# Splitting five of eight weight tiles of a first layer during its first third of tokens instead of during the attention

### What is the reference?

```python
# attention with a memory, per head: B, H, S, D = 2, 8, 576, 64
a = softmax(causal(q @ k.T / 8))
x = g * (phi(q) @ M_prev) / (phi(q) @ z_prev) + (1 - g) * (a @ v)     # -> x: 1152 x 512
# first layer: d_model 512, d_ff 2048
h = x @ w_in
x = (maximum(h, 0) + log1p(exp(-abs(h)))) @ w_out
# second layer: 8 experts of d_ff 1024, P balanced by 8 rounds of row and column scaling
out = sum(P[:, e:e+1] * (maximum(x @ w1[e], 0) @ w2[e]) for e in range(8))
```

### Which lines change?

Only the first three tiles of `w1` are now split during the attention's first three pairs. The other five are split in the first third of tokens: ScalarE writes the hi part of tile `s+3` in step `s`, behind the exponential and logarithm of hidden tile `s+2` and ahead of the split of a tile of `w2`; GpSimd writes the five lo parts ahead of its wait for the end of the attention and of its work on token sums. The loads of the weights and the amount of work stay as they were.

```diff
+    W_EARLY = 3
...
+            def split_w1(tile):                                     # GpSimd
+                pool.wait_ge(w1_hi, tile + 1)
+                pool.tensor_tensor(w1l[:, tile, :, :], raw1[:, :, tile * P:(tile + 1) * P],
+                                   w1h[:, tile, :, :].bitcast(F32), ALU.subtract).then_inc(w1_lo, 1)
...
-                    elif what == "weights":
-                        pool.wait_ge(w1_hi, pair + 1)
-                        pool.tensor_tensor(w1l[:, bass.ds(pair, 1), :, :].rearrange("p o k c -> p (o k) c"),
-                                           raw1[:, :, bass.ds(pair * P, P)],
-                                           w1h[:, bass.ds(pair, 1), :, :].rearrange("p o k c -> p (o k) c").bitcast(F32),
-                                           ALU.subtract).then_inc(w1_lo, 1)
+                    elif what == "weights" and pair < W_EARLY:
+                        split_w1(pair)
...
+            for tile in range(W_EARLY, FT):
+                split_w1(tile)
             pool.wait_ge(o_lo, G * NP + G)
             pool.wait_ge(w1_lo, FT)
...
+            def split_w1(tile):                                     # ScalarE
+                act.wait_ge(ld_w1, 16 * tile + 16)
+                copy(w1h[:, tile, :, :], raw1[:, :, tile * P:(tile + 1) * P]).then_inc(w1_hi, 1)
...
-                    elif what == "weights":
-
-                        act.wait_ge(ld_w1, 16 * pair + 16)
-                        copy(w1h[:, bass.ds(pair, 1), :, :].rearrange("p o k c -> p (o k) c"),
-                             raw1[:, :, bass.ds(pair * P, P)]).then_inc(w1_hi, 1)
+                    elif what == "weights" and pair < W_EARLY:
+                        split_w1(pair)
...
                     if not (last and s + LAG >= FT):
                         soft_exp_ln(n + LAG, s + LAG)
+                    if c == 0 and s + W_EARLY < FT:
+                        split_w1(s + W_EARLY)
                     if c == 0 and s + LAG < FT:
                         split_w2(s + LAG)
```

### What does the profiler show before the change?

The page is one execution under the profiler, slowest core; times in us unless marked ns, Lnnn a source line. Parts: engine busy times, 40 slices in busy tenths (PEclk is TensorE's granted clock), DMA queues, the critical chain, the costliest instruction groups (busy, mean ns, idle before and its releaser), DMA issues.

```text
span 1101.4 us, 19943 instructions
## 1 busy us (share of the span) xinstructions
PE 1088.4 (99%) x6752; PEld 991.2 (90%) x6752; DVE 802.6 (73%) x1402; ACT 496.2 (45%) x1127; POOL 515.1 (47%) x546
## 2 busy tenths in 40 slices
PE   7999999999999999999999999999999999999999
PEld 5888999999997899899899898999999998998997
DVE  7999775557778888776767768667676677767664
ACT  5998765667775233433333333233233232333331
POOL 7899682215358425343443525425343353424420
PEclk9999999999999999999999999999999999999999
DMA  5443001011111110210201101110111101102002
GB/s 123 102 109 91 21 1 59 1 65 51 40 39 40 39 58 20 58 58 21 76 19 57 45 32 57 38 57 19 57 57 38 57 19 57 57 19 62 16 2 86
DMA packets 67706, 52.94 MB, mean 48 GB/s; under 512 B 32576, under 2 KB 56384, under 8 KB 67648
## 3 DMA queue, kind: packets, MB, share of 16 engines
q1 hardware_dynamic: 66448, 51.93, 15.7%
q10 hardware_dynamic: 1200, 0.27, 0.1%
HBM read 49.83 MB, written 2.36 MB: 47 GB/s over the span
## 4 chain that ended last, share of the span: by engine, by line
PE 93%; DVE 2%; issue 1%; ACT 1%; POOL 1%; SPq 1%; DMA 0%; POOLq 0%; ACTq 0%; DVEq 0%
PE ps_y L1838 39%; PE ps_h L1838 29%; PE ps_g L1838 14%; PE ps_o L1838 4%; PE ps_p L1883 2%; PE ps_s L1857 2%; PE ps_s L1838 1%; PE ps_y L2124 0%; DVE zl L1275 0%; ACT h_work L1080 0%; PE ps_t L1810 0%; PE ps_t L1822 0%; DVE h L1510 0%; ACT h_work L1078 0%; DMA raw<-in_moe_w_in_dram 0%
## 5 line engine op out<-in xcount | busy, mean ns | idle before, releaser
L771 POOL TENSOR_TENSOR h<-u,p 128x256 f32<-128x256 f32 (+1 forms) x72 | 64.2, 892 | 439.5 <-DVE u L1476 439.5
L1499 DVE SCALAR_TENSOR_TENSOR zl<-h,zh 128x256 fp32r<-128x256 f32 (+1 forms) x256 | 203.7, 813 | 6.6 <-ACT zh L1063 6.6
L1838 PE MATMUL ps_y<-w2c_h,zh 128*128 128x512 f32 x512 | 199.8, 390 | 0.0
L1838 PE MATMUL ps_y<-w2c_l,zh 128*128 128x512 f32 x512 | 199.2, 389 | 0.0
L1838 PE MATMUL ps_y<-w2c_h,zl 128*128 128x512 f32 x512 | 198.9, 388 | 0.0
L1063 ACT ACTIVATE zh<-h 128x256 fp32r<-128x256 f32 (+1 forms) x256 | 106.9, 441 | 134.0 <-POOL h L771 58.9
L865 ACT ACTIVATE s<-ps_h 128x256 f32<-128x256 f32 (+1 forms) x72 | 29.4, 408 | 291.0 <-PE ps_h L1838 291.0
L764 POOL TENSOR_TENSOR w1c_l<-ws,w1c_h 128x1024 fp32r<-128x1024 f32 x36 | 104.8, 2912 | 53.2 <-ACT w1c_h L865 53.2
L1838 PEld LDWEIGHTS ps_y<-w2c_h,zl 128*128 128x128 f32 x512 | 96.1, 188 | 20.1
L1838 PEld LDWEIGHTS ps_y<-w2c_h,zh 128*128 128x128 f32 x512 | 96.2, 188 | 19.0
L1838 PEld LDWEIGHTS ps_y<-w2c_l,zh 128*128 128x128 f32 x512 | 96.2, 188 | 18.4
(11 more groups left out here) (330 smaller groups left out, 3042.3 us busy)
## 6 DMA issues: line engine op xcount, KB each, us to landing
rc<-in_moe_w_dram SPq DMA_DIRECT2D x64, 512.0 KB, 3.6
q_nat<-in_q_dram SPq DMA_DIRECT2D x16, 128.0 KB, 2.5
v_nat<-in_v_dram SPq DMA_DIRECT2D x16, 128.0 KB, 2.4
raw<-in_moe_w_in_dram SPq DMA_DIRECT2D x8, 256.0 KB, 3.3
raw<-in_moe_w_out_dram SPq DMA_DIRECT2D x8, 256.0 KB, 3.5
rc<-in_moe_w_in_dram SPq DMA_DIRECT2D x4, 512.0 KB, 5.6
rc<-in_moe_w_out_dram SPq DMA_DIRECT2D x4, 512.0 KB, 4.2
out_dram<-acc SPq DMA_DIRECT2D x8, 256.0 KB, 2.0
```

The costliest lines, as they stand in the source:

```text
L771: pool.tensor_tensor(h22[:, 0:n], u3[:, 0:n], p5[:, 0:n], ALU.add).then_inc(h22_done, 1)
L1499: dve.scalar_tensor_tensor(out=z_place(u, quarter, 1), in0=rows[:, 0:n], scalar=0.0, in1=z_place(u, quarter, 0).bitcast(F32), op0=ALU.max, ...
L1838: last = pe.matmul(dst, a[x], b[y], start=start and i == 0, stop=stop and i == 2)
```

### How fast was the old version?

| what | before |
|---|---|
| median of 3 runs, us | 1104.39 |
| span of the profiled execution, us | 1101.4 |
| TensorE busy, of the span | 1088.4 us (99%) |
| TensorE busy from 80 to 100 us (attention) | 20.00 of 20 us |
| ScalarE / GpSimd / VectorE busy from 80 to 100 us | 18.08 / 18.32 / 18.85 us |
| TensorE busy from 120 to 140 us (end of the attention) | 19.48 of 20 us |
| TensorE busy from 140 to 160 us (first third) | 20.00 of 20 us |
| ScalarE / GpSimd / VectorE busy from 140 to 160 us | 14.05 / 18.07 / 17.14 us |

### What happened to the run time?

Change in run time: +0.87%.

| | before | after |
|---|---|---|
| median, us | 1104.78 (4 runs, 1104.32 to 1106.63) | 1114.59 (4 runs, 1113.86 to 1115.22) |
| span of the profiled execution, us | 1101.4 | 1111.3 |
| TensorE busy from 140 to 160 us | 20.00 of 20 us | 14.72 of 20 us |
| ScalarE / GpSimd busy from 80 to 100 us | 18.08 / 18.32 us | 17.06 / 17.06 us |

The kernel became 9.8 us slower; the ratio is 1.0087, with a 95% interval of 1.0072 to 1.0101. The median of before moved from 1104.39 to 1104.78 us because a fourth run was taken beside the new kernel.

What follows compares the result with a forecast made beforehand. The prediction took TensorE to bound the kernel before and after; stalls of 2.0 + 4 x 1.5 = 8.0 us, against some 0.4 us at most back from the attention, led to 1112.1 us, range 1109.3 to 1114.3.

Steps and rivals of the forecast that it cites:

- a new link through ScalarE and GpSimd: First third: tile s+3's split waits behind tile s+2's logarithm; 3.57 us of link against 2.08 us of cover once ScalarE is caught up.
- nothing behind would take it up: After the first third: the 8.0 us of stalls stay lost, since TensorE is the chain to the end.
- the stall for each tile: First third, TensorE ahead of moved tiles: 2.0 us for tile 3, 1.5 us for each of tiles 4 to 7.
- TensorE's need: First third: TensorE wanted tile 3's weights at 144.82 us, while they would come at 146.9 us.
- the hand-over from GpSimd to TensorE: First third, end of the link: one of two hand-overs of about 0.05 us in bringing the split weights to TensorE.
- The attention's relief: Attention: the splits that leave were off the path; only the last pair can give back some 0.4 us at most.
- The token sums: GpSimd's sums start some 28 us later, still meeting first use in the second third; VectorE contention may add a little.
- The rival that it named: Lighter attention frees TensorE of short waits, 1 us a pair over five pairs: about 1100 us; faster by over 0.2%: 0.02.

### Why was the prediction right in its cause and too small in its size?

**The main cause.** The kernel loses 9.8 us because the split of the weights of hidden tile s+3 stands on ScalarE behind the logarithm of hidden tile s+2, which waits for TensorE to finish tile s+2; TensorE then has only one output product of 2.08 us to do while ScalarE, and GpSimd behind it, make the weights that it needs next. A loop goes round through three engines every 5.97 us, where TensorE alone needed 4.16 us. With the two calls on ScalarE exchanged, and all else as in the changed kernel, the kernel took 1105.43 us; with four of the tiles moved and each split one step further ahead of its use 1104.76 us; the kernel before took 1104.48 us beside them, and the changed kernel 1114.59 us against 1104.78 us. With only two of the five tiles moved it took 1108.12 us, 3.6 us more than before. These runs show the cause, since they took the link away in two ways and changed its number in a third.

**The direction and the mechanism.** The prediction said that the attention was bound by TensorE and would gain nothing but perhaps in its last pair, that a new link through ScalarE and GpSimd would stall TensorE ahead of tiles 3 to 7, and that nothing behind would take it up. All three held. The link was sized well up to the end of the lo part: 3.52 us from the end of a hidden tile to the end of the lo part (149.46 to 152.98 us), and 3.52 us predicted (1.56 + 0.05 + 0.63 + 1.28).

**The step that was mis-sized: the stall for each tile.** The prediction had 2.0 us for tile 3 and 1.5 us for each of tiles 4 to 7, 8.0 us in all. (Its own figures for tile 3, 146.9 and 144.82 us, differ by 2.08 us and not 2.0; and 3.57 - 2.08 is 1.49 us. The two roundings nearly cancel in the sum: 8.04 us.) Measured were 2.40 and 1.81 us, 9.65 us in all (tile 3: ScalarE's absolute value of it starts at 149.50 us, 2.56 us later than before, of which 0.16 us were there already when the first hidden tile began, at 132.25 against 132.09 us; tiles 4 to 7: 5.97 - 4.16 us each). Two things are missing in the prediction's terms:

- It counted the idle time and took the group behind it for 2.08 us. A group of 12 matmuls that follows another one takes 2.08 us more on the chain, since its first matmul starts while the last one before it is still ending. Behind a gap nothing of it overlaps. The rows of the changed kernel show both parts, 0.25 us from the first to the second matmul, where later ones come every 0.17 us, and 0.33 us for the last one instead of 0.17 us:

```profile
153.12 0.41 PE L1845 MATMUL ps_h<-xh,w1h 128*128 128x384 f32 x1 [1.57 <-POOL w1l L700]
153.37 0.33 PE L1845 MATMUL ps_h<-xl,w1h 128*128 128x384 f32 x1
153.55 0.33 PE L1845 MATMUL ps_h<-xh,w1l 128*128 128x384 f32 x1
...
155.11 0.33 PE L1845 MATMUL ps_h<-xh,w1l 128*128 128x384 f32 x1
```

  That is 0.08 + 0.16 = 0.24 us for each of five gaps, 1.2 us. The 0.16 us is also how much too late the prediction put TensorE's need: it took 144.82 us, the end of the product ahead, where the kernel before had started the hidden tile at 144.66 us:

```profile
144.66 0.33 PE L1838 MATMUL ps_h<-xh,w1h 128*128 128x384 f32 x1
```

  The profile models where a matmul ends, so the split into 1.57 us of idle time and 0.16 us leans on that model. The total doesn't. By starts alone, the first matmul came at 153.12 us instead of 151.38 us (0.17 us behind the last one ahead of it, at 151.21 us), and the second another 0.08 us late: 1.8 us.

  The Trainium skill, "TensorE: Matmul & The Clock Gate", section "Step-by-step: what each phase is for", says why a stream hides this: the drain of one matmul runs under the fill of the next, and an isolated matmul can't hide its own. The 0.16 us in this trace agrees with it in kind. Why the second matmul comes 0.08 us late is not shown.

- It took 0.05 us for the hand-over from GpSimd to TensorE; it was 0.14 us (lo part over at 152.98, first matmul at 153.12 us). That is 0.09 us for each tile, 0.45 us for the five.

**The attention's relief.** The prediction allowed up to 0.4 us of gain in the last pair; its forecast of 1112.1 us lies 0.3 us below 1104.39 + 8.0 = 1112.4 us, and it names nothing else that would take time off. The attention gave nothing back in the stretch where GpSimd had made the lo parts of tiles 3 to 5 (75.7 to 106.8 us). Two starts on TensorE, five pairs apart, first in the kernel before, then in the changed one:

```profile
44.85 0.44 PE L1857 MATMUL ps_s<-kh,qh 64*128 64x384 f32 x2
...
119.43 0.45 PE L1857 MATMUL ps_s<-kh,qh 64*128 64x384 f32 x2
```

```profile
45.08 0.45 PE L1864 MATMUL ps_s<-kh,qh 64*128 64x384 f32 x2
...
119.64 0.44 PE L1864 MATMUL ps_s<-kh,qh 64*128 64x384 f32 x2
```

The distance is 74.58 us before and 74.56 us after. In the last pair, too, at most 0.05 us came back: the lag of 0.21 us at 119.64 us was 0.16 us at the first hidden tile (132.25 against 132.09 us). The lag itself was there by 12.85 us (against 12.62 us), before the first split that the change leaves out. In the six profiled executions, one of each kernel, that instruction started between 12.62 and 13.08 us; why it differs is not shown.

**The sum.** The forecast of 1112.1 us lies 2.5 us below the measured 1114.59 us, and the top of its range, 1114.3 us, 0.3 us below. Of the 2.5 us, 1.65 us are the mis-sized stalls, 0.3 us the gain that was taken off, 0.16 us the lag with which the first hidden tile began, and 0.4 us the time of the kernel before, whose median went from 1104.39 to 1104.78 us. The range was too narrow on the upper side for a sum of five terms of one kind: an error of 0.33 us in the term counts five times.

**The token sums.** The prediction said that GpSimd's token sums, starting 28 us later, would still be ready for their use in the second third. They started 29.4 us later (171.03 against 141.61 us). The kernel before with nothing changed but these sums held back by 25.6 us took 1104.72 us against 1104.48 us: no difference that can be measured.

**The rival that it named.** The prediction named one way to a faster kernel: a lighter attention that gains about 1 us for each of five pairs. That gain isn't there: with four tiles moved and no stall left, the ratio to the kernel before is 0.9999 (0.9989 to 1.0008), and no more than 1.2 us could hide in that interval.

### What carries over to other kernels?

Before work is moved into a loop, write down behind what it waits on its engine and how far ahead of its use it ends: here 3.66 us of link (149.46 to 153.12 us) against 2.08 us of cover cost 1.8 us a turn, while one step more of distance, or one place earlier in the same engine's program, made the move nearly free. Work that needs nothing from the loop belongs ahead of the instruction that waits for the loop. Work taken from engines that merely kept pace with a busy TensorE gave nothing measurable back here. And a gap on TensorE cost more than the idle time that the profile shows for it, here 0.24 us more each.

### What did the runs show of the hardware?

- A gap on TensorE cost the idle time that the profile shows and 0.24 us more (2.32 us against 2.08 us for 12 matmuls of 128x384; of the 0.24 us, 0.16 us rests on the profile's modelled ends), here with a granted clock of 1.00 on both sides of it.
- Gaps of 1.57 us in every 5.97 us did not lower the granted clock: it stayed at 1.00 from 138 to 174 us.
- VectorE's split of a w2 tile, 0.69 us when alone, took 1.34 us in the changed kernel wherever GpSimd's split of a w1 tile was running. From VectorE's timeline:

```profile
143.03 0.69 DVE L1282 TENSOR_TENSOR w2l<-raw,w2h 128x512 fp32r<-128x512 f32 x1
...
146.19 1.34 DVE L1282 TENSOR_TENSOR w2l<-raw,w2h 128x512 fp32r<-128x512 f32 x1 [0.48 <-ACT w2h L869]
```

  GpSimd's instruction ran from 145.72 to 146.98 us, and VectorE's ended 0.55 us behind it, at 147.53 us. The Trainium skill, "SBUF — State Buffer", section "SBUF: two separate sides", says of a VectorE instruction with two inputs in SBUF and a GpSimd instruction that reads SBUF, as these two are, that whichever starts first holds a shared pair of ports as an exclusive lock for the whole instruction. The order of the two ends here agrees with that; the 0.55 us, less than the 0.69 us alone, leaves open whether all of VectorE's instruction waited. It is off the path in all these kernels, so no run here shows what it would cost on it.
